# Down products by half of the ReLU's values, and down banks announced one by one, in a three-layer kernel on one core

## The chip, the cores and the metric

The kernel runs on one core of one Trainium2 chip. The metric is the device time of one execution in microseconds (us); lower is better. The time of a kernel is the median of its runs.

## What is computed

The reference is a chain of three layers over a batch of 4, a sequence of 768 positions and 384 features:

```
attn:   a delta-rule recurrence over 768 positions, 8 heads of 48 features
moe:    h = (x^T U V)^T          # low rank 32, across positions
        u = x + h
        x = u + relu(u @ w_ch1) @ w_ch2        # 384 -> 1536 -> 384
moe2:   u = x + real(fft over positions and features of x)
        un = (u - mean) / sqrt(var + 1e-6)
        out = u + relu(un @ w_ch1) @ w_ch2     # 384 -> 1536 -> 384
```

Everything is float32. The change touches only the second product, the one with `w_ch2`, which the text calls "down" (the one with `w_ch1` is "up").

## The kernel before

**Items, halves and blocks.** The two feed-forward layers together are 8 items: 4 batches of `moe` (n = 0 to 3) and 4 of `moe2` (n = 4 to 7). An item has two halves of 384 positions (`half`), and a half has 3 tiles of 128 positions (`HT = 3`). The hidden width of 1536 is cut into 12 blocks of 128 (`FT = 12`, index `f`). There are 8 x 2 x 12 = 192 pairs of an up group and a down group.

**High and low parts.** Each float32 value is held as two float32r parts, a high one and a low one, and a product is made of three: high by high, high by low, low by high. The helper `three` (lines 2004 to 2008) issues these three matmuls into one accumulator bank; so all matmuls of the groups carry the lines L2006, L2007 and L2008.

**An up group**, `step(n, half, f)` of TensorE: 3 blocks of the contraction by 3 products, 9 matmuls into the bank `zb[f % 2]`, with 384 columns each. ScalarE then makes the high part of the ReLU's values from the bank (`hid_h`, line 1534, announces on `m_hh`), and VectorE the low part from bank and `hid_h` (`hid_l`, line 920, announces on `m_hl`). Both have two buffers, by `f % 2`.

**A down group**, `end(n, half, f)` of TensorE (line 2030): for each of the 3 tiles t, three matmuls into the bank `dn_b[t]` (which are `xb0`, `xb1` and `pb0`), with a 128x128 slice of `hid_h` or `hid_l` as the stationary operand and a block of `w2h` or `w2l` as the moving one, 384 columns. The banks collect over the 12 blocks of a half. The last matmul of the group announces on `m_dn`. Behind the 12th group VectorE waits for that one announcement and adds the three banks onto the item's rows of `x_sb`, one addition for each (line 1038), announced one by one on `m_out`.

**What a down group waits for.** Ahead of its first matmul stand the waits for `m_hl` (line 2032), and in the first group of a half (f = 0) for the three additions of the half before:

```
pe.wait_ge(m_hl, i + 1)
if f == 0 and needed(HT * (2 * n + half)):
    pe.wait_ge(m_out, HT * (2 * n + half))
```

**Order.** `program` (line 524) gives every engine the same order: the up group of the next block, then side work from a hand-written table (`beside`, line 142), then the down group of this block. So behind the last down group of a half, `end(.., 11)`, stand the up group of block 1 of the next half, the side work of block 0, and the down group of block 0, which needs the banks back. Side work at block 0 is a low-rank product ahead of the second halves of items 0 to 2 (L2071, 12 matmuls), transposes ahead of the first halves of items 4 to 7 (L2087, 3 matmuls), and products of the next item's transform (`"M"`) ahead of the second halves of items 3 to 6. Ahead of the first halves of items 1 to 3 and of the second half of item 7 there is none.

**Who else waits.** ScalarE's ReLU waits on `m_dn` for the down group two blocks earlier (line 1533), and the second layer's weights are staged on `m_dn` too (line 1524). The sync queue stores an item's tiles as their additions are announced on `m_out` (`store`, line 643; the last three stores are L660), and the program ends when all stores have landed.

**Where the layers lie in time.** The attention layer takes the first 330 us or so; its tail is interleaved with the first blocks of item 0 in an order written out by hand; from about 357 us on only the loop above runs.

Of the kernel before, what the change touches and what calls it, by code (L numbers as in the profile page):

```python
# [17 lines left out]
DM = H * D  # L18
C = 128
# [9 lines left out]
FT = F // C  # L29
ST = S // C  # L30
HT = ST // 2
# [38 lines left out]
def needed(value):  # L70

    return not isinstance(value, int) or value > 0
# [129 lines left out]
def network(nc, ctx, x_sb, q_t, q_mid, k, v, beta, cst, mem, weights, side):  # L202

    def sb(name, shape, dt):
        return ctx.enter_context(nc.sbuf_tensor(name, shape, dt))

    def sem(name):
        return ctx.enter_context(nc.semaphore(name))
# [81 lines left out]
    w2h, w2l = sb("w2h", [C, FT, DM], F32R), sb("w2l", [C, FT, DM], F32R)  # L290
    act_h, act_l = sb("act_h", [C, 2, KT, HALF], F32R), sb("act_l", [C, 2, KT, HALF], F32R)
    hid_h, hid_l = sb("hid_h", [C, 2, HALF], F32R), sb("hid_l", [C, 2, HALF], F32R)
# [7 lines left out]
    up_b, dn_b, sd_b = zb, [xb[0], xb[1], pb[0]], [pb[1], cb[0], cb[1]]  # L300
# [153 lines left out]
    m_hh = sem("m_hh")  # L454
    m_hl = sem("m_hl")
    m_dn = sem("m_dn")
    m_out = sem("m_out")
    m_sfull = sem("m_sfull")
    m_shi = sem("m_shi")
# [18 lines left out]
    def x_at(n, t):  # L478

        at = (t * B + n % B) * DM  # L480
        return x_sb[:, at:at + DM]
# [26 lines left out]
    def tile(n, half, t):  # L508

        return HT * (1 - half if n >= B else half) + t  # L510
# [74 lines left out]
    with nc.Block() as block:  # L585
# [314 lines left out]
        def _(dve):  # L900
# [131 lines left out]
            def end(n, half, f):  # L1032
                if f < FT - 1:
                    return
                dve.wait_ge(m_dn, FT * (2 * n + half + 1))
                for t in range(HT):
                    xt = x_at(n, tile(n, half, t))
                    nc.vector.tensor_tensor(xt, dn_b[t][:, 0:DM], xt, ALU.add).then_inc(m_out, 1)

# [448 lines left out]
            step(0, 0, 7)  # L1488
            staging(("w", 0, 9))
            program(side_work, step, staging, end)  # L1490

        @block.scalar
# [504 lines left out]
        def _(pe):  # L1997
# [6 lines left out]
            def three(bank, ah, al, bh, bl, start, stop):  # L2004

                nc.tensor.matmul(bank, ah, bh, start=start, stop=False)  # L2006
                nc.tensor.matmul(bank, ah, bl, start=False, stop=False)  # L2007
                return nc.tensor.matmul(bank, al, bh, start=False, stop=stop)  # L2008

            def weight_wait(n, half, f, which):  # L2010

                if n in (0, B) and half == 0 and f % CF == 0:
                    pe.wait_ge(m_w, SI["w", n // B, f + which] + 1)
# [15 lines left out]

            def end(n, half, f):  # L2030
                i = FT * (2 * n + half) + f
                pe.wait_ge(m_hl, i + 1)
                if f == 0 and needed(HT * (2 * n + half)):
                    pe.wait_ge(m_out, HT * (2 * n + half))
                if i == 0:
                    for k in range(2):
                        pe.wait_ge(s_xev[k], len(X_USE[k]))
                    pe.wait_ge(m_sfree, len(START) - 1)
                weight_wait(n, half, f, 1)
                for t in range(HT):  # L2040
                    rows = slice(C * t, C * t + C)
                    last = three(dn_b[t][:, 0:DM], hid_h[:, f % 2, rows], hid_l[:, f % 2, rows],
                                 w2h[:, f], w2l[:, f], f == 0, f == FT - 1)
                last.then_inc(m_dn, 1)

            def side_work(item):
# [684 lines left out]
            check_back(NPAIR - 1, 1)  # L2731
            step(0, 0, 2)
            end(0, 0, 0)
            end(0, 0, 1)
            step(0, 0, 3)
            end(0, 0, 2)
            step(0, 0, 4)
            step(0, 0, 5)
# [14 lines left out]
def build(nc, q_t, q_mid, k, v, beta, moe_U, moe_V, moe_w_ch1, moe_w_ch2, moe2_w_ch1, moe2_w_ch2,  # L2753
          c_gram, c_merge, c_first, c_ident, c_dft_s, c_dft_d, out):
    with ExitStack() as ctx:

        x_sb = ctx.enter_context(nc.sbuf_tensor("x_sb", [C, NC * B * DM], F32))

        u_mem, y_mem = [
            nc.dram_tensor(name, shape, F32, kind="Internal").ap()  # L2760
            for name, shape in (("u_mem", (HALF, RANK)), ("y_mem", (B, HALF, DM)))]
        mem = {"U": moe_U, "u_mem": u_mem,
               "s_spill": ctx.enter_context(nc.semaphore("s_spill"))}
        network(nc, ctx, x_sb, q_t, q_mid, k, v, beta,
                {"c_gram": c_gram, "c_merge": c_merge, "c_first": c_first, "c_ident": c_ident}, mem,
                ((moe_w_ch1, moe_w_ch2), (moe2_w_ch1, moe2_w_ch2)),
                {"V": moe_V, "dft_s": c_dft_s, "dft_d": c_dft_d, "out": out, "y_mem": y_mem, **mem})
# [23 lines left out]
```

## Time and profile before

| | us |
|---|---|
| median of 3 runs | 1008.8 |
| lowest and highest | 1008.58, 1008.82 |
| the profiled execution, its own time | 1008.62 |
| its span, first to last instruction | 1006.8 |
| TensorE busy | 981.7 (98%) |
| VectorE busy | 564.1 (56%) |
| ScalarE busy | 408.5 (41%) |
| GpSimd busy | 161.5 (16%) |

The span lies 1.8 us below the execution's own time; that part is start and end of the execution outside of the instructions. PE in the rows is TensorE's matmuls, PEld its loads of the stationary operand, which overlap the matmuls; DVE is VectorE, ACT is ScalarE, SP the sync engine's queue. A matmul is shown with the time it spends in the array, and the next one starts before it has ended, so the pace is read from the distance of two starts, not from the duration.

### The profile page before, as it was taken

How to read it: one execution, taken by the hardware profiler on the slowest of the kernel's cores; microseconds unless marked ns; L12 is line 12 of the kernel's file. 1: busy time of each engine (PE TensorE's matmuls, PEld its weight loads, DVE VectorE, ACT ScalarE, POOL GpSimd, SP SyncE). 2: the span in 40 equal slices, each digit the busy share in tenths (PEclk: the TensorE clock that was granted, in tenths of full speed). 3: DMA queues.
4: the chain of work that ended last, by engine and by line, in shares of the span. 5: the costliest groups of instructions: out<-in, count | busy, mean ns of one | idle time of the engine just before them, and what ended most of it. 6: DMA issues, size and time to landing. Idle time of an engine off the chain costs nothing.

```text
span 1006.8 us, 25927 instructions
## 1 busy us (share of the span) xinstructions
PE 981.7 (98%) x11226; PEld 938.3 (93%) x11226; DVE 564.1 (56%) x1127; ACT 408.5 (41%) x798; POOL 161.5 (16%) x184
## 2 busy tenths in 40 slices
PE   4899999999999999999999999999999999999998
PEld 3788899888988999999999999999999999999998
DVE  7889889888887543323224353754545353454222
ACT  4788778877876431222122221332122112212111
POOL 4755555443431200000000000000000000000000
PEclk9999999999999999999999999999999999999999
DMA  6222222222121310000000100320100000010011
GB/s 140 55 55 56 56 56 55 56 56 55 41 54 34 116 59 1 1 1 1 1 1 1 56 1 1 95 63 1 42 30 2 22 27 24 1 42 30 1 35 37
DMA packets 80736, 36.68 MB, mean 36 GB/s; under 512 B 53304, under 2 KB 79856, under 8 KB 80624
## 3 DMA queue, kind: packets, MB, share of 16 engines
q1 hardware_dynamic: 80624, 35.02, 13.1%
q8 instruction: 90, 1.47, 0.6%
q14 instruction: 22, 0.18, 0.1%
HBM read 30.29 MB, written 7.13 MB: 37 GB/s over the span
## 4 chain that ended last, share of the span: by engine, by line
PE 95%; DVE 2%; ACT 1%; issue 1%; POOL 1%; DMA 0%; DVEq 0%; SPq 0%; POOLq 0%
PE zb L2006 10%; PE zb L2008 10%; PE zb L2007 10%; PE xb L2006 7%; PE xb L2008 7%; PE xb L2007 7%; PE xb L2149 6%; PE pb L2269 5%; PE pb L2008 4%; PE pb L2007 4%; PE pb L2006 4%; PE zb L2129 4%; PE cb L2193 3%; PE cb L2209 2%; PE cb L2182 2%; PE cb L2205 2%
## 5 line engine op out<-in xcount | busy, mean ns | idle before, releaser
L920 DVE SCALAR_TENSOR_TENSOR hid_l<-zb,hid_h 128x384 fp32r<-128x384 f32 x192 | 106.9, 557 | 333.4 <-ACT hid_h L1534 333.3
L1534 ACT ACTIVATE hid_h<-zb 128x384 fp32r<-128x384 f32 x192 | 94.3, 491 | 456.5 <-PE zb L2008 450.4
L2006 PE MATMUL zb<-act_h,w1h 128*128 128x384 f32 x576 | 193.0, 335 | 0.0
L2008 PE MATMUL zb<-act_h,w1l 128*128 128x384 f32 x576 | 192.7, 335 | 0.0
L2007 PE MATMUL zb<-act_l,w1h 128*128 128x384 f32 x576 | 192.5, 334 | 0.0
L2006 PE MATMUL xb<-w2h,hid_h 128*128 128x384 f32 x384 | 133.8, 348 | 0.4
L2008 PE MATMUL xb<-w2h,hid_l 128*128 128x384 f32 x384 | 128.8, 335 | 0.0
L2007 PE MATMUL xb<-w2l,hid_h 128*128 128x384 f32 x384 | 128.7, 335 | 0.0
L1054 DVE CAST_PREDICATED zi<-merge_mask,zb 128x512 f16<-128x512 uint8 x144 | 100.1, 700 | 18.2 <-PE zb L2129 16.9
L2006 PEld LDWEIGHTS zb<-act_h,w1h 128*128 128x128 f32 x576 | 108.1, 188 | 0.5
L2007 PEld LDWEIGHTS zb<-act_l,w1h 128*128 128x128 f32 x576 | 108.1, 188 | 0.0
L2008 PEld LDWEIGHTS zb<-act_h,w1l 128*128 128x128 f32 x576 | 108.1, 188 | 0.0
L1592 ACT CAST xi<-xb 128x512 f16<-128x512 f32 x144 | 85.3, 592 | 34.6 <-PE xb L2149 34.2
L1112 DVE SCALAR_TENSOR_TENSOR nr<-pb,beta_now,gram_mask 128x256 f32<-128x256 f32 x180 | 75.6, 477 | 13.1 <-PE pb L2269 13.1
L1592 ACT CAST xi_t<-xb 128x512 f16<-128x512 f32 x120 | 71.3, 594 | 17.7 <-PE xb L2149 16.9
L2006 PEld LDWEIGHTS xb<-w2h,hid_h 128*128 128x128 f32 x384 | 72.2, 188 | 2.0 <-issue 1.6
L2007 PEld LDWEIGHTS xb<-w2l,hid_h 128*128 128x128 f32 x384 | 72.3, 188 | 0.0
L2008 PEld LDWEIGHTS xb<-w2h,hid_l 128*128 128x128 f32 x384 | 72.1, 188 | 0.0
L2006 PE MATMUL pb<-w2h,hid_h 128*128 128x384 f32 x192 | 64.2, 334 | 0.0
L2008 PE MATMUL pb<-w2h,hid_l 128*128 128x384 f32 x192 | 64.2, 334 | 0.0
L2007 PE MATMUL pb<-w2l,hid_h 128*128 128x384 f32 x192 | 64.1, 334 | 0.0
L742 POOL TENSOR_TENSOR r_lo<-v_in,r_hi 128x384 bf16<-128x384 f32 x48 | 45.6, 952 | 83.0 <-ACT r_hi L1607 79.1
(212 smaller groups left out, 1727.3 us busy)
## 6 DMA issues: line engine op xcount, KB each, us to landing
stage<-moe_w_ch SPq DMA_DIRECT2D x24, 384.0 KB, 3.1
kq_t<-q_t SPq DMA_DIRECT2D x24, 256.0 KB, 3.3
k_raw<-k SPq DMA_DIRECT2D x24, 192.0 KB, 3.0
v_in<-v SPq DMA_DIRECT2D x24, 192.0 KB, 2.6
y_mem<-x_sb SPq DMA_DIRECT2D x12, 192.0 KB, 6.7
out<-x_sb SPq DMA_DIRECT2D x12, 192.0 KB
out<-y_mem SPq DMA_DIRECT2D x8, 192.0 KB
stage<-c_dft_s SPq DMA_DIRECT2D x3, 385.0 KB, 3.1
```

The source lines that it names most:

```text
L742: nc.gpsimd.tensor_tensor(r_lo[:, g], v_in[c % 2][:, g], r_hi[:, g], ALU.subtract).then_inc(s_rlo[g], 1)
L920: nc.vector.scalar_tensor_tensor(hid_l[:, f % 2], up_b[f % 2][:, 0:HALF], 0.0, hid_h[:, f % 2], ALU.max, ALU.subtract).then_inc(m_hl, 1)
L1054: nc.vector.copy_predicated(blocks_all(zi[:, lv - 1, g], 1 << lv, 1), merge_mask[:, lv - 1].rearrange("p (n b) -> p n b", b=1 << lv), zb[g ...
L1112: last = nc.vector.scalar_tensor_tensor(nr[c % NQ][:, g, h], gram_bank(c, g, j, n)[:, 256 * u:256 * u + 256], beta_now[:, c % 2, g, h:h + ...
L1534: nc.scalar.activation(hid_h[:, f % 2], up_b[f % 2][:, 0:HALF], ACT.Relu).then_inc(m_hh, 1)
L1592: nc.scalar.copy(blocks_all(dst, 1 << lv, 1 - n), xb[n][:].rearrange("p (n b) -> p n b", b=1 << lv)).then_inc(s_xev[n], 1)
L2006: nc.tensor.matmul(bank, ah, bh, start=start, stop=False)
L2007: nc.tensor.matmul(bank, ah, bl, start=False, stop=False)
L2008: return nc.tensor.matmul(bank, al, bh, start=False, stop=stop)
L2129: last = nc.tensor.matmul(zb[g][:, 64 * u:64 * u + 64], n_t[:, 2 * (c % 2) + g, u], blocks(x[:, u], 1 << lv, 1), start=True, stop=True)
L2149: last = nc.tensor.matmul(xb[n][:, 64 * u:64 * u + 64], a, b, start=True, stop=True)
L2269: last = nc.tensor.matmul(gram_bank(c, g, j, n)[:, 256 * u:256 * u + 256], pair[:, 0], pair.rearrange("p a t -> p (a t)"), start=True, sto ...
```

## The change

It has three parts, all in the down groups:

1. A down group of blocks 0 to 10 issues the same 9 matmuls in another order: first the six whose stationary operand is `hid_h` (tile 0 with `w2h` and `w2l`, then tiles 1 and 2), then the three with `hid_l`. The wait ahead of the group is for `m_hh`, and the wait for `m_hl` stands ahead of the last three.
2. The last group of a half (block 11) keeps the order tile by tile, behind both waits. The last matmul into bank 0 announces on a new semaphore `m_bank[0]`, that into bank 1 on `m_bank[1]`, that into bank 2 on `m_dn` as before. VectorE waits ahead of each of its three additions for that bank alone.
3. In the first group of a half TensorE waits ahead of each tile's first matmul for that bank's addition alone, not for all three ahead of the group.

```
@@ VectorE
             def end(n, half, f):
                 if f < FT - 1:
                     return
-                dve.wait_ge(m_dn, FT * (2 * n + half + 1))
                 for t in range(HT):
+                    if t < HT - 1:
+                        dve.wait_ge(m_bank[t], 2 * n + half + 1)
+                    else:
+                        dve.wait_ge(m_dn, FT * (2 * n + half + 1))
                     xt = x_at(n, tile(n, half, t))
                     nc.vector.tensor_tensor(xt, dn_b[t][:, 0:DM], xt, ALU.add).then_inc(m_out, 1)

@@ TensorE
             def end(n, half, f):
                 i = FT * (2 * n + half) + f
-                pe.wait_ge(m_hl, i + 1)
-                if f == 0 and needed(HT * (2 * n + half)):
-                    pe.wait_ge(m_out, HT * (2 * n + half))
+                pe.wait_ge(m_hh, i + 1)
                 if i == 0:
                     for k in range(2):
                         pe.wait_ge(s_xev[k], len(X_USE[k]))
                     pe.wait_ge(m_sfree, len(START) - 1)
                 weight_wait(n, half, f, 1)
+                rows = [slice(C * t, C * t + C) for t in range(HT)]
+                if f == FT - 1:
+                    pe.wait_ge(m_hl, i + 1)
+                    for t in range(HT):
+                        last = three(dn_b[t][:, 0:DM], hid_h[:, f % 2, rows[t]], hid_l[:, f % 2, rows[t]],
+                                     w2h[:, f], w2l[:, f], False, True)
+                        if t < HT - 1:
+                            last.then_inc(m_bank[t], 1)
+                    last.then_inc(m_dn, 1)
+                    return
                 for t in range(HT):
-                    rows = slice(C * t, C * t + C)
-                    last = three(dn_b[t][:, 0:DM], hid_h[:, f % 2, rows], hid_l[:, f % 2, rows],
-                                 w2h[:, f], w2l[:, f], f == 0, f == FT - 1)
+                    if f == 0 and i > 0:
+                        pe.wait_ge(m_out, HT * (2 * n + half - 1) + t + 1)
+                    for w in (w2h, w2l):
+                        nc.tensor.matmul(dn_b[t][:, 0:DM], hid_h[:, f % 2, rows[t]], w[:, f],
+                                         start=(f == 0 and w is w2h), stop=False)
+                pe.wait_ge(m_hl, i + 1)
+                for t in range(HT):
+                    last = nc.tensor.matmul(dn_b[t][:, 0:DM], hid_l[:, f % 2, rows[t]], w2h[:, f],
+                                            start=False, stop=False)
                 last.then_inc(m_dn, 1)
```

## Rows read from the trace of the kernel before

**Rows 1.** The profile's page: span, busy time by engine, TensorE's granted clock.

```profile
span 1006.8 us, 25927 instructions
...
PE 981.7 (98%) x11226; PEld 938.3 (93%) x11226; DVE 564.1 (56%) x1127; ACT 408.5 (41%) x798; POOL 161.5 (16%) x184
...
PEclk9999999999999999999999999999999999999999
```

**Rows 2.** Waits of TensorE's weight loads: total us, times, longest us.

```profile
PEld xb L2006 <- issue: 1.6, 4, 0.4
```

**Rows 3.** Timeline of one undisturbed pair of groups: start us, duration us, engine.

```profile
994.88 0.33 PE L2006 MATMUL zb<-act_h,w1h 128*128 128x384 f32 x1
...
996.44 0.33 PE L2006 MATMUL xb<-w2h,hid_h 128*128 128x384 f32 x1
...
997.48 0.33 PE L2006 MATMUL pb<-w2h,hid_h 128*128 128x384 f32 x1
...
998.00 0.33 PE L2006 MATMUL zb<-act_h,w1h 128*128 128x384 f32 x1
```

**Rows 4.** Timeline from the end of item 0 to item 1.

```profile
412.85 0.33 PE L2008 MATMUL xb<-w2h,hid_l 128*128 128x384 f32 x1
...
413.22 0.56 DVE L920 SCALAR_TENSOR_TENSOR hid_l<-zb,hid_h 128x384 fp32r<-128x384 f32 x1 [2.56 <-ACT hid_h L1534]
...
413.89 0.33 PE L2008 MATMUL pb<-w2h,hid_l 128*128 128x384 f32 x1
...
414.26 1.02 DVE L1038 TENSOR_TENSOR x_sb<-xb,x_sb 128x384 f32<-128x384 f32 x2 [0.48 <-PE pb L2008]
...
415.20 0.55 DVE L1038 TENSOR_TENSOR x_sb<-pb,x_sb 128x384 f32<-128x384 f32 x1
...
415.45 0.34 PE L2008 MATMUL zb<-act_h,w1l 128*128 128x384 f32 x1
...
415.86 0.19 PEld L2006 LDWEIGHTS xb<-w2h,hid_h 128*128 128x128 f32 x1 [0.40 <-issue]
415.89 0.41 PE L2006 MATMUL xb<-w2h,hid_h 128*128 128x384 f32 x1
...
416.14 0.34 PE L2007 MATMUL xb<-w2l,hid_h 128*128 128x384 f32 x1
```

**Rows 5.** Timeline of the weight loads at three other beginnings of a half.

```profile
496.28 0.19 PEld L2006 LDWEIGHTS xb<-w2h,hid_h 128*128 128x128 f32 x1 [0.40 <-issue]
...
576.68 0.19 PEld L2006 LDWEIGHTS xb<-w2h,hid_h 128*128 128x128 f32 x1 [0.40 <-issue]
...
968.23 0.19 PEld L2006 LDWEIGHTS xb<-w2h,hid_h 128*128 128x128 f32 x1 [0.40 <-issue]
```

**Rows 6.** Timeline of TensorE at the beginnings of items 4 and 5.

```profile
664.89 0.49 PE L2087 MATMUL pb<-ident,work 128*128 128x128 f32 x3
665.14 0.42 PE L2006 MATMUL xb<-w2h,hid_h 128*128 128x384 f32 x1
...
753.07 0.49 PE L2087 MATMUL cb<-ident,work 128*128 128x128 f32 x3
753.34 0.41 PE L2006 MATMUL xb<-w2h,hid_h 128*128 128x384 f32 x1
```

**Rows 7.** Timeline of the end of the program.

```profile
1001.47 0.33 PE L2008 MATMUL xb<-w2h,hid_l 128*128 128x384 f32 x1
...
1001.99 0.33 PE L2008 MATMUL xb<-w2h,hid_l 128*128 128x384 f32 x1
...
1002.50 0.34 PE L2008 MATMUL pb<-w2h,hid_l 128*128 128x384 f32 x1
1002.88 1.02 DVE L1038 TENSOR_TENSOR x_sb<-xb,x_sb 128x384 f32<-128x384 f32 x2 [2.04 <-PE pb L2008]
...
1003.82 0.55 DVE L1038 TENSOR_TENSOR x_sb<-pb,x_sb 128x384 f32<-128x384 f32 x1
...
1004.40 0.38 SPq L660 DMA_DIRECT2D out<-x_sb  x1
```

More of the change, by code:

```diff
@@ L456, in network @@
     m_dn = sem("m_dn")
+    m_bank = [sem(f"m_bank{t}") for t in range(HT - 1)]
     m_out = sem("m_out")
```

## The prediction

> **What bounds the kernel now.** I read the page first. TensorE is busy for 981.7 of the 1006.8 us and its granted clock stands at nine tenths or more in every slice [rows 1], so a change pays only if it shortens TensorE's stream or what lies behind its last matmul. Other engines are idle nearly half of the time or more, so work moved there is free unless TensorE waits for it.
>
> The down groups are the place of the change, so I asked next what TensorE's weight loads wait for. The reader is to see one row: ahead of the first load of a down group there are 4 waits with 1.6 us in all, 0.4 us each [rows 2]. No wait for `hid_l` (line 920) stands in that view. The timeline places the four at 415.86, 496.28, 576.68 and 968.23 us [rows 4, 5]. These are the beginnings of a half that have no side work at block 0: the first halves of items 1 to 3 and the second half of item 7.
>
> The timeline of the first says why. The last down matmul of item 0 starts at 413.89 and VectorE starts the first of its three additions at 414.26, 0.37 later. The additions start 0.47 apart (414.26 to 415.20 are two such steps), and the third ends at 415.75. TensorE has had only the 9 matmuls of the next up group to fill that time; the last of them starts at 415.45, the next matmul is due at 415.62 and starts at 415.89, and its successor at 416.14 [rows 4].
>
> What pace is due comes from the undisturbed stretch: 18 matmuls from 994.88 to 998.00 are 3.12 us, 0.1733 each. The up group takes 1.56 of it and the down group 1.56, whether there is a wait ahead of the group or not, and the last three matmuls (997.48 to 998.00) take 0.52, a third of that [rows 3].
>
> Last, the end. Behind the last matmul (start 1002.50) lie three additions, started at 1002.88 to 1003.82, and the third store is issued at 1004.40 [rows 7]. TensorE does nothing there, and it is all on the path to the end.
>
> **Part 1, the order of the nine matmuls.** The same number of matmuls and of weight loads, of the same sizes, so by count 0. It lets the group begin without `hid_l`. That is worth something only where TensorE waits for `hid_l`, and it doesn't: in the example `hid_l` of the next block ends at 413.22 + 0.56 = 413.78, and its down group is due at 415.62, 1.84 us later [rows 4]. Gain 0. The cover is the up group between them (1.56 us) and part of the down group; without that cover the new order would be worth up to six matmuls, 1.04 us a group. Nothing new is late: the second wait, ahead of the seventh matmul, has 1.84 + 1.04 us of slack.
>
> What it may cost isn't shown directly, so it is bounded. (a) The added wait in the middle of 176 groups (11 of 12 blocks, 16 halves), and 16 second waits ahead of the last groups. What is queued behind it on TensorE are the next weight load and all later matmuls; ScalarE waits for the group's `m_dn`. The nearest row is the wait for `hid_l` ahead of a down group that is met in time: the matmul behind it starts on the beat (996.44, 1.56 after 994.88) [rows 3]. So 0 by that row. The dearest row is a load that was held until its wait was met: the distance to the second matmul is 0.25 instead of 0.17 [rows 4], 0.08 more; 192 times 0.08 is 15.4 us. I take 0, since the new waits are met long before. (b) Changes of bank: a down group has two inside it now and five after, three more in 176 groups, 528. The down group of 996.44 to 998.00 has two changes inside it and the up group of 994.88 to 996.44 none, and both take 1.56 [rows 3], so a change costs under 0.01 / 2 = 0.005 us, at most 2.6 us in all. I take 0.
>
> **Part 2, one announcement for each bank.** In the last group of a half the third matmul of bank 0 starts at 412.85 and that of bank 2 at 413.89 [rows 4]. With 0.37 from matmul to addition, bank 0 is ready for VectorE at 413.22, bank 1 at 413.74. But VectorE's order has the next block's `hid_l` ahead of the additions, until 413.78 [rows 4]. So the additions start at about 413.8, 414.3 and 414.7 in place of 414.26, 414.73 and 415.20, and end at 414.3, 414.8 and 415.3. The cost: 32 more announcements (2 in each of 16 halves) and 32 waits on VectorE, which sits idle there. An announcing matmul is followed on the beat (the matmuls behind the announcing ones, at 996.44 and 998.00, are on it) [rows 3]. I take 0; the bound above is again 0.08 for each, 2.6 us.
>
> The Trainium skill speaks against this part: "TensorE: Matmul & The Clock Gate", section "The cost: per-tile semaphore tail", says that increments by consecutive matmuls serialize and gives 26.3 ns for each. By that, 32 increments would be an estimated 0.84 us, and the sum below would be 1007.1; the rows of this case, where a matmul with an announcement is followed on the beat, don't show it.
>
> **Part 3, the banks given back one by one.** TensorE needs bank 0 at 415.62, bank 1 two matmuls later (415.97), bank 2 at 416.31, and gets them at 414.3, 414.8 and 415.3. All four waits go, even without part 2's full effect. Each costs now 415.45 to 416.14 = 0.69 for two steps that take 0.35, so 0.345, and the other three show the same 0.40 ahead of the load [rows 4, 5]. Four times 0.345 is 1.38 us. The other starts of a half have side work that covers the additions: behind the transposes the down group starts 0.25 after the first transpose at item 4 and 0.27 at item 5 [rows 6]. The 0.02 is what the wait still takes there; items 5 to 7, 0.06 us. What would be late next at these places is `hid_l`, with 1.84 us of slack.
>
> **The end.** Bank 0's last matmul starts at 1001.47, bank 1's at 1001.99, bank 2's at 1002.50; VectorE has been idle for 2.04 us by 1002.88 [rows 7], so nothing stands in the way of the additions. They start 0.38 behind each: 1001.85, 1002.37, 1002.88. The third starts at 1002.88 in place of 1003.82, and what follows it moves with it: 0.94 us. The stores come 0.52 apart in place of 0.47, so they are in each other's way no more than now. Bounds: 0.94, and 1.03 (the first addition's shift) if it is the chain of stores that sets the end.
>
> **The sum.** 1.38 + 0.06 + 0.94 = 2.38 us. On the profiled execution's own 1008.62 that gives 1006.24; on the median of the three runs, 0.18 above it, 1006.42. I say 1006.3. What a measurement here can tell from no change is about 0.2%, 2.0 us: faster begins at 1006.8.
>
> **The rivals.**
> - *Slower: the wait in the middle of the group breaks the stream.* If a wait that is already met still holds the next weight load, each of 192 costs up to 0.08 us, and the time is 1008.6 - 2.4 + 15.4 = 1021.6. It decides from 0.0124 us a wait (2.38 / 192), and makes the kernel slower by 0.2% from 0.023. Against it: two such waits in each undisturbed pair, on the beat [rows 3]. For it: there is none between two down matmuls in this trace. Chance 0.06.
> - *A small loss in each group*, of changing banks or of the wait, too small for the rows: 0.002 to 0.012 us in 176 groups takes 0.4 to 2.1 us back, 1006.6 to 1008.3. Chance 0.12, most of it within 0.2%.
> - *Announcements cost.* 32 of them at up to 0.08: up to 1008.8; at a third of that 1007.1. Chance 0.06.
> - *The starts of a half keep their stall*, because something else than the additions holds it (it is "issue" that ends it in the view [rows 2]). Only the end gains: 1007.7. Against it: the third addition ends 0.11 before the load starts [rows 4]. Chance 0.07.
> - *The end gains nothing*, the last store being bound by something that doesn't move: 1007.2. Chance 0.06.
>
> The likeliest has 0.63, with its own range 1006.0 to 1006.8; a twentieth of it ends above the line of 0.2%. The range over all, 1005.9 to 1007.8, takes in the two cases of half a gain and the lower half of the small losses, and leaves out some 0.13. Faster by over 0.2%: 0.61. Within 0.2%: the rest of the likeliest, both halves of a gain, announcements and most of the small losses, 0.32. Slower: 0.07.
>
> **What would show it.** In the profile after: no weight load of a down group with 0.40 of idle time ahead of it at the four places, and 2 to 3 us less span; additions at the change of item 0.4 to 0.5 earlier against the last matmul, the second and third right behind; undisturbed pairs still 3.12 us for 18 matmuls, with the six and the three 0.17 apart. At the end, the third addition 0.38 behind the start of the last matmul in place of 1.32. I am wrong if the pair takes more than 3.13 us (the wait or the banks), if a 0.4 is left at a start of a half, or if the last store's landing doesn't follow its issue.

## The result and the profile after

The changed kernel takes 1005.77 us (median of 7 runs, 1005.53 to 1006.16); the kernel before, run beside it, 1008.58 (1008.38 to 1008.82). The ratio is 0.9972, with a 95% interval of 0.9962 to 0.9982: 2.8 us or 0.28% faster. The sign was forecast, the size was not: 2.38 us were summed up, and 1005.77 lies 0.13 below the range of 1005.9 to 1007.8. Its profiled execution took 1005.53 us, with a span of 1003.7.

The page of the changed kernel, the rows that answer to [rows 1], and its group for the weight loads of `hid_h` for `w2h` in the first two banks, the first load of each down group of blocks 0 to 10 among them (out<-in xcount | busy, mean ns | idle before):

```profile
span 1003.7 us, 25943 instructions
...
PE 978.4 (97%) x11226; PEld 936.6 (93%) x11226; DVE 562.6 (56%) x1127; ACT 408.3 (41%) x798; POOL 161.9 (16%) x184
...
PEclk9999999999999999999999999999999999999999
...
L2056 PEld LDWEIGHTS xb<-w2h,hid_h 128*128 128x128 f32 x352 | 66.2, 188 | 0.2
```

As many matmuls and loads as before; the 1.6 us of [rows 2] are gone. The 16 more instructions are as many as the last groups, where two waits (for `m_hh` and `m_hl`) now stand ahead of one matmul.

The timeline of the changed kernel from the end of item 0 to item 1, the place of [rows 4]:

```profile
412.38 0.33 PE L2012 MATMUL xb<-w2h,hid_l 128*128 128x384 f32 x1
...
412.75 0.56 DVE L921 SCALAR_TENSOR_TENSOR hid_l<-zb,hid_h 128x384 fp32r<-128x384 f32 x1 [2.56 <-ACT hid_h L1538]
...
413.23 1.01 DVE L1042 TENSOR_TENSOR x_sb<-xb,x_sb 128x384 f32<-128x384 f32 x2
...
413.42 0.33 PE L2012 MATMUL pb<-w2h,hid_l 128*128 128x384 f32 x1
...
414.15 0.55 DVE L1042 TENSOR_TENSOR x_sb<-pb,x_sb 128x384 f32<-128x384 f32 x1
...
414.98 0.33 PE L2012 MATMUL zb<-act_h,w1l 128*128 128x384 f32 x1
...
415.15 0.33 PE L2056 MATMUL xb<-w2h,hid_h 128*128 128x384 f32 x1
...
415.32 0.33 PE L2056 MATMUL xb<-w2l,hid_h 128*128 128x384 f32 x1
```

The first addition starts 0.19 ahead of the start of the last down matmul (before: 0.37 behind it), right behind `hid_l` on VectorE. That is 0.56 earlier, a little more than the 0.4 to 0.5 forecast; the third ends at 414.70, 0.45 ahead of the next down group, which starts on the beat, 0.17 behind the up group, with its successor 0.17 further on. The two steps are 0.34 in place of 0.69.

An undisturbed pair of the changed kernel, on TensorE, answers to [rows 3]:

```profile
994.39 0.33 PE L2056 MATMUL xb<-w2h,hid_h 128*128 128x384 f32 x1
...
995.43 0.51 PE L2060 MATMUL xb<-w2h,hid_l 128*128 128x384 f32 x2
...
995.95 0.33 PE L2010 MATMUL zb<-act_h,w1h 128*128 128x384 f32 x1
...
997.51 0.33 PE L2056 MATMUL xb<-w2h,hid_h 128*128 128x384 f32 x1
```

3.12 us again: six matmuls in 1.04, three in 0.52, nine in 1.56. The wait in the middle and five changes of bank leave no mark.

The end of the program, against [rows 7] (the row of SPq is three stores, from the issue of the first; the last row stands in a window of its own and is the third alone):

```profile
999.80 1.10 DVE L1042 TENSOR_TENSOR x_sb<-xb,x_sb 128x384 f32<-128x384 f32 x2 [1.00 <-PE xb L2012]
...
1000.38 1.40 SPq L661 DMA_DIRECT2D out<-x_sb  x3
1000.49 0.34 PE L2012 MATMUL pb<-w2h,hid_l 128*128 128x384 f32 x1
1000.86 0.56 DVE L1042 TENSOR_TENSOR x_sb<-pb,x_sb 128x384 f32<-128x384 f32 x1
```

```profile
1001.45 0.33 SPq L661 DMA_DIRECT2D out<-x_sb  x1
```

The third addition starts 0.37 behind the start of the last matmul (before: 1.32), 0.95 less. But from the last matmul's start to the end of the span it is 3.26 us (1003.75 - 1000.49, with the span's end to a hundredth) in place of 4.34 (1006.84 - 1002.50), 1.08 less, and that is more than 0.95.

One more place differs, and the forecast had passed it by. VectorE and the weight loads of the kernel before, where the attention layer ends:

```profile
357.71 0.55 DVE L920 SCALAR_TENSOR_TENSOR hid_l<-zb,hid_h 128x384 fp32r<-128x384 f32 x1
...
357.98 0.19 PEld L2008 LDWEIGHTS zb<-act_h,w1l 128*128 128x128 f32 x1
358.31 0.19 PEld L2006 LDWEIGHTS xb<-w2h,hid_h 128*128 128x128 f32 x1
358.42 0.19 PEld L2007 LDWEIGHTS xb<-w2l,hid_h 128*128 128x128 f32 x1
358.59 0.19 PEld L2008 LDWEIGHTS xb<-w2h,hid_l 128*128 128x128 f32 x1
```

and of the changed kernel:

```profile
357.60 0.19 PEld L2012 LDWEIGHTS zb<-act_h,w1l 128*128 128x128 f32 x1
357.78 0.19 PEld L2056 LDWEIGHTS xb<-w2h,hid_h 128*128 128x128 f32 x1
357.95 0.19 PEld L2056 LDWEIGHTS xb<-w2l,hid_h 128*128 128x128 f32 x1
358.12 0.19 PEld L2056 LDWEIGHTS xb<-w2h,hid_h 128*128 128x128 f32 x1
```

Before, `hid_l` ends at 358.26, and the first load of the down group starts at 358.31, 0.33 behind its predecessor; now it is 0.18. Over the three steps shown (357.98 to 358.59 and 357.60 to 358.12) it is 0.61 against 0.52, 0.09 us; the load waited for `hid_l`, and now waits for `hid_h`. These rows also tell how much of the 3.1 us between the two spans is no gain of the change: up to this load the changed kernel's execution is ahead by 0.38 us (357.98 to 357.60) with the same work in it; 3.1 less 0.4 is 2.7.

### The profile page after: what moved, and what is told of

Its sections match the earlier page's. It is cut to its first block, busy times and chain, and to the rows that moved or that the text cites. A ratio compares the mean times of both kernels' runs of the same rounds, so it can differ in the third digit from the quotient of the medians.

```text
span 1003.7 us, 25943 instructions
## 1 busy us (share of the span) xinstructions
PE 978.4 (97%) x11226; PEld 936.6 (93%) x11226; DVE 562.6 (56%) x1127; ACT 408.3 (41%) x798; POOL 161.9 (16%) x184
## 3 DMA queue, kind: packets, MB, share of 16 engines
q8 instruction: 90, 1.47, 0.6%
## 4 chain that ended last, share of the span: by engine, by line
PE 95%; DVE 2%; issue 1%; ACT 1%; POOL 1%; DMA 0%; SPq 0%; DVEq 0%; POOLq 0%
PE xb L2056 12%; PE zb L2010 10%; PE zb L2012 10%; PE zb L2011 10%; PE xb L2167 6%; PE pb L2056 6%; PE xb L2060 6%; PE pb L2287 5%; PE zb L2147 3%; PE pb L2060 3%; PE cb L2211 3%; PE cb L2227 2%; PE cb L2200 2%; PE cb L2223 2%; PE cb L2184 1%; PE pb L2270 1%
## 5 line engine op out<-in xcount | busy, mean ns | idle before, releaser
L2056 PE MATMUL xb<-w2h,hid_h 128*128 128x384 f32 x352 | 122.8, 349 | 0.0
L2056 PE MATMUL xb<-w2l,hid_h 128*128 128x384 f32 x352 | 118.1, 335 | 0.0
L2060 PE MATMUL xb<-w2h,hid_l 128*128 128x384 f32 x352 | 89.3, 334 | 0.0
L2056 PEld LDWEIGHTS xb<-w2h,hid_h 128*128 128x128 f32 x352 | 66.2, 188 | 0.2
L2056 PEld LDWEIGHTS xb<-w2l,hid_h 128*128 128x128 f32 x352 | 66.3, 188 | 0.0
L2060 PEld LDWEIGHTS xb<-w2h,hid_l 128*128 128x128 f32 x352 | 63.7, 188 | 0.0
L2056 PE MATMUL pb<-w2h,hid_h 128*128 128x384 f32 x176 | 58.9, 335 | 0.0
L2056 PE MATMUL pb<-w2l,hid_h 128*128 128x384 f32 x176 | 58.9, 335 | 0.0
L2060 PE MATMUL pb<-w2h,hid_l 128*128 128x384 f32 x176 | 58.8, 334 | 0.0
```

The source lines that it names most:

```text
L2056: nc.tensor.matmul(dn_b[t][:, 0:DM], hid_h[:, f % 2, rows[t]], w[:, f], start=(f == 0 and w is w2h), stop=False)
L2060: last = nc.tensor.matmul(dn_b[t][:, 0:DM], hid_l[:, f % 2, rows[t]], w2h[:, f], start=False, stop=False)
```

## The experiments

In each set of runs the kernel before ran beside the others, and each difference is against its median there.

**The three parts one by one.** Part 1 alone, with one wait for three additions and one announcement as before:

```
-                pe.wait_ge(m_hl, i + 1)
+                pe.wait_ge(m_hh, i + 1)
...
+                for t in range(HT):
+                    for w in (w2h, w2l):
+                        nc.tensor.matmul(dn_b[t][:, 0:DM], hid_h[:, f % 2, rows[t]], w[:, f],
+                                         start=(f == 0 and w is w2h), stop=False)
+                pe.wait_ge(m_hl, i + 1)
+                for t in range(HT):
+                    last = nc.tensor.matmul(dn_b[t][:, 0:DM], hid_l[:, f % 2, rows[t]], w2h[:, f],
+                                            start=False, stop=False)
```

> The change's part 1 alone: in blocks 0 to 10 the six matmuls with hid_h first, then the three with hid_l, and the wait for m_hl ahead of the last three; one announcement for three banks and one wait for three additions as before. Theory A (the order is worth nothing but at one place, the first down group behind the attention layer's tail, where hid_l ends late and holds a weight load): 0.10 us faster, 1008.5 against 1008.6, four waits of 0.4 us ahead of a load still there, and the second matmul of that one group 0.17 behind the first in place of 0.27. Rival B (the 0.4 us by which the forecast fell short come from the order): 0.4 to 0.5 us faster. Rival C (the added waits or changes of bank cost): slower by 0.3 us or more.

1008.77 us against 1008.93, ratio 0.9997 (0.9988 to 1.0007): 0.16 us, not told from nothing. TensorE's weight loads still wait four times, and for nothing else in these groups:

```profile
PEld xb L2050 <- issue: 1.6, 4, 0.4
```

The interval is about 1 us to either side, so the medians speak against rival B (0.4 to 0.5 us faster) and rival C (0.3 us or more slower) but don't settle it. The traces do, as the table at the end of this section shows: 0.11 us less from the end of the attention layer to the last matmul.

Part 2 alone (VectorE's three waits are those of the change too):

```
+                    if f == FT - 1 and t < HT - 1:
+                        last.then_inc(m_bank[t], 1)
```

> Part 2 alone: each bank's last matmul of a half announces, VectorE waits for one bank at a time; TensorE still waits for all three additions together, order as before. Theory A (the third addition then ends 0.35 us before TensorE needs it, and the end gains too): all four stalls gone (1.4 us), the end 0.93 us shorter plus 0 to 0.15 for the store's landing: 2.4 to 2.6 us faster. Rival (TensorE needs the banks one by one for the stalls to go): only the end, 1.0 us faster. Rival (each of 32 announcements costs 26 ns): 0.8 us less gain than theory A says.

1006.16 against 1008.93, 0.9972 (0.9961 to 0.9983): 2.77 us, nearly the whole gain. The wait for three additions together stays, and yet none of the four stalls does.

Part 3 alone:

```
-                if f == 0 and needed(HT * (2 * n + half)):
-                    pe.wait_ge(m_out, HT * (2 * n + half))
...
                 for t in range(HT):
+                    if f == 0 and i > 0:
+                        pe.wait_ge(m_out, HT * (2 * n + half - 1) + t + 1)
```

> Part 3 alone: TensorE waits ahead of each tile's first matmul for that bank's addition; one announcement for three banks, order as before. Theory A (bank 0 is announced free 0.8 us before it is needed at a start of a half, bank 2 0.5 us before): all four stalls gone, the end as before: 1.4 to 1.6 us faster. Rival (the third addition is still late for the third bank): some 0.2 us of stall left in front of the third tile, 0.5 us faster.

1007.20 against 1008.93, 0.9984 (0.9975 to 0.9993): 1.73 us, 0.1 above what was expected. Its profile has no stall of 0.4 left at the starts of a half, but a wait for `hid_l` is now long enough to be listed:

```profile
PEld xb L2006 <- DVE hid_l L920: 0.2, 1, 0.2
```

It is not the load behind the attention layer, which is late here as before (358.49 to 358.82, 0.33), but one in the third down group from there:

```profile
363.79 0.96 DVE L915 TENSOR_TENSOR w2l<-stage,w2h 128x768 fp32r<-128x768 f32 x1 [0.96 <-ACT w2h L1527]
364.67 0.55 DVE L920 SCALAR_TENSOR_TENSOR hid_l<-zb,hid_h 128x384 fp32r<-128x384 f32 x1
...
365.27 0.19 PEld L2006 LDWEIGHTS xb<-w2h,hid_h 128*128 128x128 f32 x1 [0.25 <-DVE hid_l L920]
```

VectorE was busy making the low part of the next `w2` and came to `hid_l` late. In the kernel before the same pair of instructions stands 0.4 us earlier against the end of the attention layer, and nothing waits. Part 3 puts no wait in this group. So in the old order one more group can be held, by 0.2 us in this execution, and that is part 1's to cure as well.

Parts 2 and 3 without part 1 (the two edits above together, with VectorE's waits bank by bank):

> Parts 2 and 3 without part 1: the old order of matmuls behind the wait for m_hl. Theory A: the whole change less 0.10 us, 2.6 to 2.7 us faster than before, the same as part 2 alone within 0.1 us. Rival B (part 1 carries 0.4 us): 2.3 us faster.

1006.15 against 1008.93, 0.9973 (0.9962 to 0.9984): 2.78 us, the same as part 2 alone. So either part removes the stalls, part 2 alone shortens the end, and part 3 adds nothing to it. The difference of parts 2 and 3 is, by these medians, 1007.20 - 1006.16 = 1.04 us; the traces put the end alone at 4.33 and 3.29 us behind the last matmul's start, 1.04 again.

**What waits, announcements and banks cost.** The changed kernel with waits that are already met:

```
                         for w in (w2h, w2l):
+                            if t or w is w2l:
+                                pe.wait_ge(m_hh, i + 1)
```

and likewise `m_hl` ahead of the second and third matmul with `hid_l`.

> The changed kernel with a wait that is already met ahead of every matmul of a down group of blocks 0 to 10 (m_hh ahead of the six, m_hl ahead of the three): 7 more in each of 176 groups, 1232 more waits. Theory A (a wait that is met costs TensorE nothing, as its load is taken ahead anyway): as the changed kernel, 2.8 us below before, within 0.3. Rival (a wait in the stream holds the next load): up to 0.08 us each, 99 us; at the 0.0124 us a wait from which the change would have given nothing, 15 us slower.

1005.83 against 1008.76, 0.9972 (0.9961 to 0.9983): 2.93 us below before. The changed kernel with more announcements (`.then_inc(m_more, 1)` on each further down matmul of blocks 0 to 10):

> The changed kernel with an announcement on a semaphore that nobody waits for behind each further matmul of the down groups of blocks 0 to 10: 8 in each of 176 groups, 1408 more. Theory A (an announcement is made beside the next matmul): as the changed kernel, 2.8 us below before, within 0.3. Rival (the Trainium skill, TensorE: Matmul & The Clock Gate, section The cost: per-tile semaphore tail, taken as a cost of the stream): an estimated 26.3 ns each, 37 us slower.

1006.10, 0.9973 (0.9962 to 0.9984): 2.66 us below before. The changed kernel with another bank at each matmul:

```
-                for t in range(HT):
+                for w in (w2h, w2l):
...
-                    for w in (w2h, w2l):
+                    for t in range(HT):
```

> The changed kernel with the six matmuls with hid_h ordered by weight part first (three tiles with w2h, then three with w2l), so that every matmul of a group goes to another bank than the one ahead of it: 8 changes of bank inside a group in place of 5, 528 more. Theory A (a change of bank costs nothing): as the changed kernel, 2.8 us below before, within 0.3. Rival (a change costs up to 0.005 us, the bound of the forecast): up to 2.6 us slower than the changed kernel. The waits for the additions of banks 1 and 2 come two matmuls earlier, which 0.5 us of slack covers.

1006.20, 0.9976 (0.9967 to 0.9985): 2.56 us below before, in the same set. All are as the changed kernel within 0.3 us. The last is the slowest of the three by 0.1 to 0.4, but its pairs of groups keep the beat to the hundredth; on TensorE:

```profile
991.84 0.51 PE L2056 MATMUL xb<-w2h,hid_h 128*128 128x384 f32 x2
992.18 0.33 PE L2056 MATMUL pb<-w2h,hid_h 128*128 128x384 f32 x1
992.36 0.51 PE L2056 MATMUL xb<-w2l,hid_h 128*128 128x384 f32 x2
...
994.96 0.51 PE L2056 MATMUL xb<-w2h,hid_h 128*128 128x384 f32 x2
```

994.96 - 991.84 is 3.12. With 1232 more waits or 1408 more announcements a cost of even 0.001 us each would have been over 1 us. One limit of the first of these runs: its profile counts 25973 instructions, only 30 more than the changed kernel's. That is the number of places where the added wait is the second one ahead of its matmul (tiles 1 and 2 in 15 first groups). So, by this count, the other waits are carried by an instruction that was there anyway, and it is waits of that kind that the run shows to be free.

**What the new order is worth without cover.** In both kernels, on TensorE, the next up group of the last half is issued behind the down group:

```
+            def step_late(n, half, f):
+                if n == N_ITEMS - 1 and half == 1 and f > 0:
+                    held.append((n, half, f))
+                else:
+                    step(n, half, f)
+            def end_first(n, half, f):
+                end(n, half, f)
+                while held:
+                    step(*held.pop())
```

> The kernel before, with TensorE's next up group issued behind the down group instead of ahead of it in blocks 1 to 11 of the last half: the up group no longer covers the ReLU. Each of 11 down groups waits for hid_l: 0.37 from the last up matmul to the ReLU, 0.52 to hid_l's start, 0.56 for it, 0.08 to the matmul, 1.53 in place of 0.17, with 0.08 to restart 1.44 us. 15.8 us slower than before.

1026.21 against 1008.79, ratio 1.0174 (1.0157 to 1.0191): 17.4 us slower.

> The changed kernel with the same cover taken away. Theory A (the new order is worth hid_l's lateness where there is no cover, and nothing where there is): 10 groups wait for hid_h alone, 0.97 in place of 0.17 plus 0.08, 0.88 us each, the 11th 1.44; 10.2 us above the changed kernel, 7.4 above before, 8.4 below the kernel before without cover (2.8 of it the change's gain with cover, 5.6 the ten times 0.56). Rival (the second wait, for hid_l, takes the place of the first): 13 us or more above before.

1016.43, ratio 1.0075 (1.0060 to 1.0090): 7.6 us above before, 9.8 below the old order without cover. One group of the old order, without weight loads:

```profile
984.95 0.34 PE L2008 MATMUL zb<-act_h,w1l 128*128 128x384 f32 x1
...
985.32 0.49 ACT L1534 ACTIVATE hid_h<-zb 128x384 fp32r<-128x384 f32 x1 [4.10 <-PE zb L2008]
985.84 0.56 DVE L920 SCALAR_TENSOR_TENSOR hid_l<-zb,hid_h 128x384 fp32r<-128x384 f32 x1 [4.04 <-ACT hid_h L1534]
986.46 0.45 PE L2006 MATMUL xb<-w2h,hid_h 128*128 128x384 f32 x1 [1.17 <-DVE hid_l L920]
```

and one of the new order:

```profile
984.64 0.34 PE L2012 MATMUL zb<-act_h,w1l 128*128 128x384 f32 x1
985.02 0.49 ACT L1538 ACTIVATE hid_h<-zb 128x384 fp32r<-128x384 f32 x1 [3.48 <-PE zb L2012]
985.54 0.56 DVE L921 SCALAR_TENSOR_TENSOR hid_l<-zb,hid_h 128x384 fp32r<-128x384 f32 x1 [3.42 <-ACT hid_h L1538]
985.56 0.44 PE L2056 MATMUL xb<-w2h,hid_h 128*128 128x384 f32 x1 [0.58 <-ACT hid_h L1538]
...
986.71 0.51 PE L2060 MATMUL xb<-w2h,hid_l 128*128 128x384 f32 x2
```

The down group starts 1.51 behind the last up matmul in the one and 0.92 in the other, 0.59 less a group, and the seventh matmul (986.71) follows its predecessor (986.54) by 0.17, on the beat: the second wait doesn't take the first one's place. The 1.6 us by which the first kernel is slower than expected are a stall that the expectation left out. Its first down group of the last half lost its cover too and waits for the three additions (the waits of its weight loads):

```profile
PEld xb L2006 <- issue: 3.2, 4, 2.0
```

2.0 at one of the four in place of 0.4. In the new order the same place waits 0.5 us ahead of the first bank (`PEld xb L2056 <- issue: 0.5, 1, 0.5`) and 0.2 more ahead of the third (`PEld pb L2056 <- DVE x_sb L1042: 0.2, 1, 0.2`). Parts 2 and 3 both act there, and no run takes them apart, so what part 3 gives in this place is not shown.

**The end.** The changed kernel itself, beside the two that follow:

> The changed kernel itself, beside the next two: 2.7 to 2.9 us below before.

1006.03 against 1008.88, 0.9973 (0.9963 to 0.9983): 2.85 us. The same with the last 18 down matmuls in another order:

```
+                if n == N_ITEMS - 1 and half == 1 and f == FT - 2:
+                    pe.wait_ge(m_hl, i + 1)
+                    for t in range(2):
+                        three(dn_b[t][:, 0:DM], hid_h[:, f % 2, rows[t]], hid_l[:, f % 2, rows[t]],
+                              w2h[:, f], w2l[:, f], False, False)
+                    return
...
+                    for g in (f - 1, f):
+                        three(dn_b[2][:, 0:DM], hid_h[:, g % 2, rows[2]], hid_l[:, g % 2, rows[2]],
+                              w2h[:, g], w2l[:, g], False, g == f).then_inc(m_dn, 1)
+                    return
```

> The changed kernel with the last 18 down matmuls in another order: block 10 for tiles 0 and 1, block 11 for tiles 0 and 1, then both blocks for tile 2. Bank 0 is complete one matmul earlier than now, bank 1 three. Theory D (the three last stores come faster than the DMA engines move them, so the end lies 2.97 us behind the first store's issue; a store alone would take some 1.80 from its issue): the first store is issued 0.17 earlier against the last matmul, and the end is bounded by the third, 0.96 + 1.80 behind the last matmul's start in place of 2.86: 0.10 us less, 1.80 from the third issue to the end of the wait. Rival (the end follows the last store's issue whatever the others do): 1.90 as in the changed kernel, no gain.

1006.21, 0.9973 (0.9962 to 0.9983): 0.18 above the changed kernel, no gain. And the changed kernel with the third store alone, so that 256 rows of the output are left unwritten (the final wait for the stores is lowered to match):

```
+                    if n == N_ITEMS - 1 and t < HT - 1:
+                        continue
```

> The changed kernel without the stores of the last item's first two tiles of the last half (those rows of the output are left unwritten); only the third store is made. Theory D: 1.80 us from its issue to the end of the wait for the stores, against 1.90 in the changed kernel. Rival: 1.90.

1006.27 in its single run. Its store, and the span of 1004.5:

```profile
1002.17 0.34 SPq L663 DMA_DIRECT2D out<-x_sb  x1
```

From the third store's issue to the end of the span it is 2.3 us there, where it is alone, and 2.3 again (1003.75 - 1001.45) in the changed kernel, against 2.44 (1006.84 - 1004.40) before. The gain of 0.10 that theory D expected of more room between the stores isn't there: the changed kernel had already reached what one store takes. But the first half of D holds. From the first store's issue to the end of the span it is 3.37 us before (1003.47), after (1000.38) and in part 3 alone (1002.58), whether the stores come 0.47 or 0.53 apart. Only with the third tile last is it 3.50 (first store 1001.35, span 1004.85), and there the end goes by the third store, issued at 1002.56, 2.3 us ahead of it. The DMA engines are at their full share in the middle of the three stores. The kernel before:

```profile
core 0: us, PE busy (x) PEld busy (x) DVE busy (x) ACT busy (x) POOL busy (x), PEclk, DMA share, GB/s
1003.50:1004.50 1.00, 0.00 (x0) 0.00 (x0) 0.87 (x2) 0.00 (x0) 0.00 (x0) 1.00 0.18 68
1004.50:1005.50 1.00, 0.00 (x0) 0.00 (x0) 0.00 (x0) 0.00 (x0) 0.00 (x0) 1.00 1.02 363
1005.50:1006.50 1.00, 0.00 (x0) 0.00 (x0) 0.00 (x0) 0.00 (x0) 0.00 (x0) 1.00 0.44 160
```

So before, three stores 0.47 apart stood in a line, and the end went by the first one's issue. That moved from 0.97 behind the start of the last matmul (1003.47 - 1002.50) to 0.11 ahead of it (1000.38 - 1000.49): 1.08 us, which is what the end gained. The third store's issue moved by 0.94 only (1.90 behind the last matmul's start before, 0.96 after).

**The same runs, read between two places of their traces.** The load shown at 357.98 (357.60 in the changed kernel) starts anywhere from 357.60 to 358.80 in these executions, with the same work ahead of it. That is the attention layer's own spread, and it is in every median. Counted from this load, to the start of the last matmul and from there to the end of the span, in us:

| kernel | load to last matmul | less than before | last matmul to end |
|---|---|---|---|
| before | 644.52 | | 4.34 |
| part 1 alone | 644.41 | 0.11 | 4.33 |
| part 2 alone | 642.93 | 1.59 | 3.29 |
| part 3 alone | 643.13 | 1.39 | 4.33 |
| parts 2 and 3 | 643.00 | 1.52 | 3.27 |
| changed | 642.89 | 1.63 | 3.26 |
| changed, second execution | 642.86 | 1.66 | 3.28 |
| 1232 more waits | 642.84 | 1.68 | 3.27 |
| 1408 more announcements | 642.86 | 1.66 | 3.26 |
| a change of bank at each matmul | 642.82 | 1.70 | 3.27 |

These are single executions, but the five with the changed order and both other parts agree to 0.07 us, where their medians differ by 0.4. Waits, announcements and changes of bank cost nothing at this grain; the whole change is worth 1.63 to 1.66 in the loop and 1.06 to 1.08 at the end, 2.7 us together.

## Why the prediction was wrong in size

**The step that failed** is the sum: its terms were too small, and the range left no room above them. The sum said 2.38; the traces say 2.7. The end was put at 0.94 and gave 1.08, part 1 was put at 0 and gave 0.10, and each stall gave a little more than the 0.345 it was put at.

**The bound and the stalls**: the mechanism was right. The four places were the four, TensorE's stream set the time, and all four stalls went. The term was 1.38 and 0.06 for the three transposes; at the shown place two steps went from 0.69 to 0.34, as summed. A few hundredths more came in the matmuls behind them: over the stretch of 78 matmuls around each place the changed kernel is 0.36 to 0.38 shorter, 1.47 for the four. Behind the transposes of item 5 the down group now starts 0.25 behind the first transpose (751.49 to 751.74), the 0.02 of [rows 6] gone.

**Who does it**: missed. The forecast gave the stalls to part 3 ("even without part 2's full effect"). That is true and half of it: part 2 alone does the same, since the third addition then ends 0.3 us before the whole group is due, a sum the forecast had made (415.3 against 415.62) and not read that way. The two parts are two cures for one stall.

**The end**: the term that was mis-sized most. 0.94 was summed from the third addition's shift, with "the stores come 0.52 apart in place of 0.47, so they are in each other's way no more than now". The rest of that thought was that they were in each other's way before: the end went by the first store, whose shift the forecast had as its upper bound (1.03). The rows gave 1.08.

**Part 1 worth 0**: missed by 0.1 us. "No wait for `hid_l` stands in that view" was true of the view of waits, which leaves short gaps out. One load was held by 0.15 us, in the group behind the attention layer, which the forecast hadn't looked at; its 1.84 us of slack was read at item 1 and taken for every group. The loads behind it made up a part, and 0.09 to 0.10 was left in TensorE's stream. The 0.16 us of part 1's median is inside its noise; its trace gave 0.11. What it saves varies, as the extra 0.2 us of waiting in part 3 alone shows.

**The costs taken as 0** (waits, announcements, changes of bank): right for the pace of the stream, and now shown with 1232 more waits, 1408 more announcements and 528 more changes of bank. The Trainium skill gives 26.3 ns for an increment ("TensorE: Matmul & The Clock Gate", section "The cost: per-tile semaphore tail"), by which 1408 of them would be an estimated 37 us. This trace doesn't agree: from the load to the last matmul it is 642.86 us with them and 642.86 to 642.89 without.

**The sum and the range.** With what the traces show it is 1.47 for the stalls, 0.06 for the transposes, 0.10 for part 1 and 1.08 for the end, 2.71 us; the medians moved by 2.81 and 2.85 in two sets. The last 0.1 lies inside the spread that the attention layer gives every median, and no run ties it to the change. The same spread may be why part 3's median gain (1.73) is more than the 1.39 of its trace; that is not shown. The range's lower end stood only 0.34 below the sum, although the end had an unused upper side (1.03) and `hid_l` hadn't been looked for at the other groups. By how much the result fell outside (0.13 us) is partly chance: the median of before that the range was set against (1008.80, three runs) came out 0.2 lower (1008.58) with seven. That the terms were 0.3 us too small is not chance.

## What to carry to other kernels

A stall at a hand-over has two ends, the producer that announces in one piece and the consumer that waits for the whole; mending either one may be enough, so sum each alone before adding them up. At a program's end ask which transfer sets the landing: where the last stores come faster than they are moved, it is the first one's issue that counts, until a single store's own time is reached. Reordering a group by which operand comes last is worth just the lateness that nothing covers: 0.1 us in all here, and 0.59 us a group where the cover was taken away.

Where two runs differ by tenths of a microsecond, count between two places of their traces, so that the spread of what lies ahead drops out.

## What had not been expected of the hardware

Waits that are met (one ahead of a matmul) and announcements are free in this stream to about 0.0001 us each: 1232 and 1408 more left the stretch of 643 us within 0.1 us of the changed kernel's. With three stores of 192 KB outstanding the DMA engines moved 363 GB/s at a share of 1.02. One store alone still needed 2.3 us from its issue to the end of the span, and the three together 3.4 us from the first one's, about a microsecond more than one.
